# GpSimd waits for VectorE's step, and the weight remainders are rounded one piece earlier: a scan, two expert blocks and one TensorE

## The chip, the cores and the metric

One core of one Trainium2 chip runs the kernel. The metric is device time in microseconds (us); 1163.2 us is the median of three runs of the kernel before.

## What is computed

The reference, cut to what matters:

```python
f = lower_bound + (1 - lower_bound) * sigmoid(f_logit); i = 1 - f
for t in range(S):                       # S = 6080 tokens, D = 256
    h = f[:, t] * h + i[:, t] * x[:, t]; y[:, t] = h
h = y @ w_in1                            # 256 -> 2048
P = a[0] + a[1]*h + a[2]*h2 + a[3]*h3    # h2 = h*h, h3 = h2*h
Q = 1.0 + abs(b[0])*abs(h) + abs(b[1])*h2
x = (P / (Q + 1e-06)) @ w_out1           # 2048 -> 256
r = maximum(x @ w_in2, 0)
out = (r * r) @ w_out2
```

## The kernel before

Tokens lie along the free dimension. Twelve tiles: tile 0 has 448 tokens (HEAD), the others 512. A tile has eight steps (STEPS), and a step takes two chunks of 128 of the 2048 inner features; so the main loops run over n, a global step number, with t, s = divmod(n, 8). Instructions on both chunks have 896 elements per partition in tile 0 and 1024 behind it.

Every operand of a matmul is split into a part rounded to the fast float format ("hi") and a remainder ("lo"), and each product is three matmuls (hi·hi, hi·lo, lo·hi). So each tensor that is multiplied needs a rounding, on ScalarE, and a subtraction that gives the remainder, on VectorE or GpSimd.

Five instruction streams run side by side, and semaphores hold them together:

- **TensorE** (L213), step n: up1(n), down2(n-12), down1(n-2), up2(n-10), each a stage of 12 or 24 matmuls. up1 writes h1 (in tile 0 it alternates between two buffers, h1_of; later there is one, and up1(n) waits for num_done n, VectorE's last reading of it); down1(n-2) waits for g1lo_done, VectorE's end of quotient(n-2).
- **ScalarE**, step n: squares(n-11) (L320, L323, L324), linear_parts(n) (L330 and L332; L332 ends abs_done), reciprocal(n-1) (L337, L340, L342), then round_piece(EARLY + n) (L313), which rounds one of 16 pieces of the weights, then parts of the gates (L282, L284, L289). It is in order: what stands behind a waiting instruction waits too.
- **VectorE**, step n: numerator(n) (L419, L420, L422: each reads the matmul result h from PSUM and at most one tensor in SBUF), then quotient(n-1) (L430, L432, L434, L436: two inputs in SBUF each), then a part of the next tile's scan: a reciprocal (L388) at s = 0, 1, 3, 4, or a multiply and a scan (L394, L398, two SBUF inputs) at s = 5 and 6, or keep_state (L402) at s = 7. x1_rest (L407, at s = 7) and x2_rest (L412, at s = 2) stand ahead of the quotient or the numerator.
- **GpSimd**, step n: it waits for abs_done n+1, then takes the remainder of the second block's activations, L500, for n-11, then the remainder of a weight piece, lo_piece (L487), which also waits for the piece's rounding. Both read two tensors in SBUF.
- **SP** issues the transfers in order. Piece c below 8 lies in the ring wraw; pieces 8, 10, 12, 14 pass through y_sb and 9, 11, 13, 15 through wlate. At n = 7 the queue has the loads of f and x for tile 2 (load_x(2) waits for x1_rest(1) and keep_state(1), VectorE's last instruction of step 7), and behind them, at n = 8, load_piece(10), at n = 9 load_piece(11), and so on; load_piece(c) waits for w_lo of piece c-2.

The line that sets which piece is rounded in which step is `EARLY, IN_RING = 2, 8`; EARLY stands in ScalarE's stream and in GpSimd's.

Of the kernel before, what the change touches and what calls it, by code (L numbers as in the profile page):

```python
# [21 lines left out]
def build(nc, x, f_logit, lower_bound, w_in1, w_out1, a, b, w_in2, w_out2, out):  # L22
    D, S = x.shape
    FF = w_in1.shape[1]
    KD = D // P
    FC = FF // P
    STEPS = FC // GC
    TILES = -(-S // TOK)
# [11 lines left out]
    with ExitStack() as ctx:  # L40
# [3 lines left out]
        def sem(name):  # L44
            return ctx.enter_context(nc.semaphore(name))
# [44 lines left out]
        gated, scanned, carried = sem("gated"), sem("scanned"), sem("carried")  # L90
# [5 lines left out]
        g1hi_done, back_done, rest_done, g1lo_done = (sem(k) for k in ("g1hi_done", "back_done", "rest_done", "g1lo_done"))  # L96
# [7 lines left out]
        def need(eng, semaphore, count):  # L104
            if count > 0:
                eng.wait_ge(semaphore, count)

        def width(t):
            return HEAD if t == 0 else TOK

        def wide(n):
            return width(n // STEPS)
# [12 lines left out]
        def g2_wait(eng, m):  # L125
            if m >= LAST:
                eng.wait_ge(g2lo_last, m + 1 - LAST)
            else:
# [5 lines left out]
        pieces = sorted(((w, q) for w in range(4) for q in range(WQ)),  # L134
                        key=lambda p: (use_lag[p[0]] + p[1] * STEPS // WQ, p))

        EARLY, IN_RING = 2, 8

        def raw_of(c):

# [11 lines left out]
        def piece_of(c):  # L152
            w, q = pieces[c]
            hi, lo = targets[w]
            raw = raw_of(c)[0]
            if w % 2 == 0:
                cols = slice(q * FF // WQ, (q + 1) * FF // WQ)
                src = sources[w].rearrange("(k p) f -> p k f", p=P)[:, :, cols]
                return src, raw.rearrange("p (k f) -> p k f", k=KD), hi[:, :, cols], lo[:, :, cols]
            rows = slice(q * CQ, (q + 1) * CQ)  # L160
            src = sources[w].rearrange("(c p) d -> p c d", p=P)[:, rows, :]
            return src, raw.rearrange("p (c d) -> p c d", c=CQ), hi[:, rows, :], lo[:, rows, :]
# [111 lines left out]
        def _(act):  # L274
# [11 lines left out]
            def affine_gate(t, k):  # L286
                act.wait_ge(gate_recip, 2 * (KD * t + k + 1))
                g = gate_sb[:, k, 0:width(t)]
                act.activation(g, g, ACT.Identity, scale=lb_one[:, k:k + 1], bias=lb[:, k:k + 1]).then_inc(gate_ready, 1)  # L289
# [20 lines left out]
            def round_piece(c):  # L310
                _, raw, hi, _ = piece_of(c)
                act.wait_ge(raw_of(c)[1], 16 * raw_of(c)[2])
                act.activation(hi, raw, ACT.Copy).then_inc(w_hi, 1)  # L313
# [34 lines left out]
            affine_gate(0, 0)  # L348
            round_piece(1)
            affine_gate(0, 1)  # L350
            for k in range(KD):
                act.wait_ge(scanned, k + 1)
                act.activation(x1[0][:, k, 0:HEAD], hid_sb[:, k, 0:HEAD], ACT.Copy).then_inc(x1hi_first[k], 1)

            for n in range(GROUPS + LAG_DOWN2 + STEPS):
                t, s = divmod(n, STEPS)
# [125 lines left out]
        @block.gpsimd  # L482
        def _(pool):
            def lo_piece(c):
                _, raw, hi, lo = piece_of(c)
                pool.wait_ge(w_hi, c + 1)
                nc.gpsimd.tensor_tensor(lo, raw, hi.bitcast(F32), ALU.subtract).then_inc(w_lo, 1)  # L487

            for c in range(EARLY):
                lo_piece(c)  # L490
            for n in range(GROUPS):

                pool.wait_ge(abs_done, n + 1)
                m = n - LAG_RELU
                if m >= 0:
                    act2, hi, lo = relu_sb[:, :, 0:wide(m)], g2[0][:, m % 2, :, 0:wide(m)], g2[1][:, m % 2, :, 0:wide(m)]
                    need(pool, down2_done, m - 1)
                    pool.wait_ge(g2hi_done, m + 1)
                    pool.wait_ge(square_done, m + 1)
                    nc.gpsimd.tensor_tensor(lo, act2, hi.bitcast(F32), ALU.subtract).then_inc(g2lo_done, 1)  # L500
                if EARLY + n < len(pieces):
                    lo_piece(EARLY + n)


INPUTS = ("x", "f_logit", "lower_bound", "moe_w_in", "moe_w_out", "moe_a", "moe_b", "moe2_w_in", "moe2_w_out")
# [19 lines left out]
```

## Time and profile before

| | |
|---|---|
| median of three runs (1161.42, 1163.2, 1163.75) | 1163.2 us |
| the profiled execution's own time | 1163.0 us |
| its span, first to last instruction | 1161.2 us |
| TensorE busy | 1069.3 us, 92% |
| VectorE busy | 1001.3 us, 86% |
| ScalarE busy | 887.5 us, 76% |
| GpSimd busy | 243.6 us, 21% |
| chain that ended last: TensorE, VectorE | 69%, 20% |

The time of an execution is the span and 1.8 us around it. The page cuts the span into 40 slices of 29 us: TensorE stands at 2, 5, 5, 6, 7, 8, 8 tenths in the first seven and at 9 from the eighth on, VectorE at 4 and then 8 to 9 from the second on. So the first 200 us are read apart from the rest.

### The profile page before, as it was taken

To read this page: it belongs to the slowest core of one execution; us is meant where nothing else is said; L and a number is where in the kernel's file an instruction comes from. 1 tells how busy PE (TensorE), PEld (TensorE's weight loads), DVE (VectorE), ACT (ScalarE), POOL (GpSimd) and SP (SyncE) were. 2 spreads that over 40 slices of the span, in tenths; PEclk is the share of its full clock that TensorE was granted. 3 is DMA by queue.
4 is the path that set the end of the run, shared out by engine and by line. 5 is a ranking of instruction groups with operands and counts; after the bars stand their busy time and mean duration, and the time that the engine had idled before them with its cause. 6 is when DMAs were issued, how large, how long until landed. Compare 5 with 4: busy or idle time off the path is not lost.

```text
span 1161.2 us, 12060 instructions
## 1 busy us (share of the span) xinstructions
PE 1069.3 (92%) x4608; PEld 881.6 (76%) x4608; DVE 1001.3 (86%) x820; ACT 887.5 (76%) x894; POOL 243.6 (21%) x105
## 2 busy tenths in 40 slices
PE   2556788999999999999999999999999999999897
PEld 1445576888888888888888888888888888888676
DVE  4999899889989989989989989989989989887421
ACT  4665686888878878878878878878878878778454
POOL 2222241212212212212122122122122122122000
PEclk9777899999999999999999999999999999999899
DMA  6002100000000000000000000000000000000000
GB/s 220 29 2 71 55 19 19 19 17 19 19 19 19 19 19 19 19 19 19 19 19 19 19 19 19 19 19 19 19 19 19 19 19 1 1 19 1 0 19 19
DMA packets 17017, 27.84 MB, mean 24 GB/s; under 512 B 1600, under 2 KB 6464, under 8 KB 16960
## 3 DMA queue, kind: packets, MB, share of 16 engines
q1 hardware_dynamic: 16416, 26.03, 7.1%
q10 hardware_dynamic: 544, 1.05, 0.3%
q8 instruction: 36, 0.59, 0.2%
q14 instruction: 21, 0.17, 0.0%
HBM read 20.84 MB, written 6.23 MB: 23 GB/s over the span
## 4 chain that ended last, share of the span: by engine, by line
PE 69%; DVE 20%; issue 6%; ACT 4%; DMA 1%; SPq 0%; DVEq 0%; ACTq 0%
PE y L213 35%; PE h L213 34%; DVE g_hi L430 3%; DVE q_sb L432 3%; DVE p_sb L422 3%; DVE p_sb L434 2%; DVE lin_sb L419 2%; DVE g_lo L436 2%; DVE gate_sb L388 2%; ACT relu_sb L320 1%; ACT relu_sb L324 1%; ACT q_sb L332 1%; DVE x_lo L412 1%; DMA coef<-lower_bound_dram 1%; DVE hid_sb L394 0%
## 5 line engine op out<-in xcount | busy, mean ns | idle before, releaser
L500 POOL TENSOR_TENSOR g_lo<-relu_sb,g_hi 128x1024 fp32r<-128x1024 f32 (+1 forms) x85 | 204.0, 2401 | 720.5 <-ACT q_sb L332 720.5
L213 PE MATMUL y<-g_hi,wout_hi 128*128 128x512 f32 (+1 forms) x768 | 306.6, 399 | 51.5 <-DVE g_lo L436 37.0
L213 PE MATMUL h<-x_hi,win_hi 128*128 128x512 f32 (+1 forms) x768 | 301.8, 393 | 35.9 <-DVE x_lo L458 20.6
L213 PE MATMUL y<-g_lo,wout_hi 128*128 128x512 f32 (+1 forms) x768 | 303.9, 396 | 0.0
L213 PE MATMUL y<-g_hi,wout_lo 128*128 128x512 f32 (+1 forms) x768 | 303.6, 395 | 0.0
L213 PE MATMUL h<-x_lo,win_hi 128*128 128x512 f32 (+1 forms) x768 | 300.8, 392 | 0.0
L213 PE MATMUL h<-x_hi,win_lo 128*128 128x512 f32 (+1 forms) x768 | 300.2, 391 | 0.0
L320 ACT ACTIVATE relu_sb<-h 128x1024 f32<-128x1024 f32 (+1 forms) x96 | 97.9, 1020 | 189.9 <-PE h L213 183.5
L213 PEld LDWEIGHTS y<-g_hi,wout_hi 128*128 128x128 f32 x768 | 148.1, 193 | 90.1 <-issue 36.2
L213 PEld LDWEIGHTS h<-x_hi,win_hi 128*128 128x128 f32 x768 | 146.8, 191 | 67.7 <-issue 23.9
L419 DVE TENSOR_TENSOR lin_sb<-lin_sb,h 128x1024 f32<-128x1024 f32 (+1 forms) x96 | 115.7, 1205 | 79.1 <-ACT q_sb L332 79.0
L213 PEld LDWEIGHTS y<-g_hi,wout_lo 128*128 128x128 f32 x768 | 148.3, 193 | 29.9
L213 PEld LDWEIGHTS y<-g_lo,wout_hi 128*128 128x128 f32 x768 | 148.3, 193 | 28.7
L213 PEld LDWEIGHTS h<-x_hi,win_lo 128*128 128x128 f32 x768 | 146.5, 191 | 29.3
L213 PEld LDWEIGHTS h<-x_lo,win_hi 128*128 128x128 f32 x768 | 146.4, 191 | 28.7
L330 ACT ACTIVATE lin_sb<-h,coef 128x1024 f32<-128x1024 f32 (+1 forms) x96 | 113.6, 1184 | 29.3 <-PE h L213 29.2
L430 DVE SCALAR_TENSOR_TENSOR g_hi<-p_sb,coef,r_sb 128x1024 fp32r<-128x1024 f32 (+1 forms) x96 | 132.1, 1377 | 3.3 <-ACT r_sb L342 3.3
L432 DVE SCALAR_TENSOR_TENSOR q_sb<-q_sb,g_hi 128x1024 f32<-128x1024 f32 (+1 forms) x96 | 124.8, 1300 | 3.3
L434 DVE SCALAR_TENSOR_TENSOR p_sb<-p_sb,coef,q_sb 128x1024 f32<-128x1024 f32 (+1 forms) x96 | 122.3, 1274 | 3.4
L436 DVE TENSOR_TENSOR g_lo<-p_sb,r_sb 128x1024 fp32r<-128x1024 f32 (+1 forms) x96 | 118.6, 1236 | 3.3
L422 DVE SCALAR_TENSOR_TENSOR p_sb<-lin_sb,coef,h 128x1024 f32<-128x1024 f32 (+1 forms) x96 | 121.3, 1264 | 0.0
L420 DVE SCALAR_TENSOR_TENSOR q_sb<-q_sb,coef,h 128x1024 f32<-128x1024 f32 (+1 forms) x96 | 121.3, 1263 | 0.0
(42 smaller groups left out, 939.2 us busy)
## 6 DMA issues: line engine op xcount, KB each, us to landing
gate_sb<-f_logit_dram SPq DMA_DIRECT2D x22, 256.0 KB, 2.6
hid_sb<-x_dram SPq DMA_DIRECT2D x11, 512.0 KB, 3.7
out_dram<-y_sb SPq DMA_DIRECT2D x11, 512.0 KB, 2.8
wraw<-moe_w_out_dram SPq DMA_DIRECT2D x4, 512.0 KB, 7.9
wlate<-moe_w_in_dram SPq DMA_DIRECT2D x3, 512.0 KB, 5.7
y_sb<-moe_w_out_dram SPq DMA_DIRECT2D x3, 512.0 KB, 3.9
wraw<-moe_w_in_dram ACTq DMA_DIRECT2D x2, 512.0 KB, 5.9
wraw<-moe_w_in_dram SPq DMA_DIRECT2D x2, 512.0 KB, 7.9
```

The lines of the kernel that those rows point to most:

```text
L213: last = nc.tensor.matmul(dst, w[wi], m[mi], start=start and i == 0, stop=stop and i == 2)
L320: act.activation(relu, h2[:, :, 0:tok], ACT.Relu).then_inc(relu_done, 1)
L330: act.activation(lin_sb[:, :, 0:wide(n)], h, ACT.Identity, scale=a_coef[3], bias=a_coef[2]).then_inc(lin_done, 1)
L388: nc.vector.reciprocal(part, part).then_inc(gate_recip, 1)
L419: nc.vector.tensor_tensor(lin, lin, h, ALU.mult).then_inc(cubic_done, 1)
L420: nc.vector.scalar_tensor_tensor(out=q, in0=q, scalar=b0_abs, in1=h, op0=ALU.add, op1=ALU.mult).then_inc(signed_done, 1)
L422: nc.vector.scalar_tensor_tensor(out=p, in0=lin, scalar=a_coef[1], in1=h, op0=ALU.add, op1=ALU.mult).then_inc(num_done, 1)
L430: nc.vector.scalar_tensor_tensor(out=hi, in0=p, scalar=a_coef[0], in1=r, op0=ALU.add, op1=ALU.mult).then_inc(g1hi_done, 1)
L432: nc.vector.scalar_tensor_tensor(out=q, in0=q, scalar=Q_ONE, in1=hi.bitcast(F32), op0=ALU.add, op1=ALU.mult).then_inc(back_done, 1)
L434: nc.vector.scalar_tensor_tensor(out=p, in0=p, scalar=a_coef[0], in1=q, op0=ALU.add, op1=ALU.subtract).then_inc(rest_done, 1)
L436: nc.vector.tensor_tensor(lo, p, r, ALU.mult).then_inc(g1lo_done, 1)
L500: nc.gpsimd.tensor_tensor(lo, act2, hi.bitcast(F32), ALU.subtract).then_inc(g2lo_done, 1)
```

## The change

EARLY becomes 3: ScalarE rounds piece 2 before the main loop and piece n+3, not n+2, in step n. GpSimd takes the remainder of piece 2 before its loop, and piece n+2 in step n from n = 1 on, so its own slots keep their pieces. Ahead of its instructions in step n GpSimd now waits also for g1lo_done n-1 (the end of quotient(n-2), the last arithmetic of VectorE's step n-1), and where step n-1 ends with a scan (s = 5, 6), for that scan too.

```diff
-        EARLY, IN_RING = 2, 8
+        EARLY, IN_RING = 3, 8
...
             round_piece(1)
             affine_gate(0, 1)
+            round_piece(2)
             for k in range(KD):
                 act.wait_ge(scanned, k + 1)
...
                 pool.wait_ge(abs_done, n + 1)
+                need(pool, g1lo_done, n - 1)
+                t, s = divmod(n - 1, STEPS)
+                if s in (5, 6) and t + 1 < TILES:
+                    pool.wait_ge(scanned, KD * (t + 1) + s - 4)
                 m = n - LAG_RELU
...
-                if EARLY + n < len(pieces):
-                    lo_piece(EARLY + n)
+                if n and EARLY + n - 1 < len(pieces):
+                    lo_piece(EARLY + n - 1)
```

The order of instructions on TensorE, VectorE and SP is the same in both kernels. On ScalarE it changes. First place: ScalarE between the prologue's gates and the first rounding of x, before:

```order
L289 ACTIVATE gate_sb<-gate_sb,coef 128x448 [waits gate_recip]
L353 ACTIVATE x_hi<-hid_sb 128x448 [waits scanned] x2
L330 ACTIVATE lin_sb<-h,coef 128x2x448 [waits up1_done]
L332 ACTIVATE q_sb<-h,coef 128x2x448
L313 ACTIVATE wout_hi<-wraw 128x1024 [waits w_loaded2]
```

and with the change:

```order
L289 ACTIVATE gate_sb<-gate_sb,coef 128x448 [waits gate_recip]
L313 ACTIVATE wout_hi<-wraw 128x1024 [waits w_loaded2]
L354 ACTIVATE x_hi<-hid_sb 128x448 [waits scanned] x2
L330 ACTIVATE lin_sb<-h,coef 128x2x448 [waits up1_done]
L332 ACTIVATE q_sb<-h,coef 128x2x448
L313 ACTIVATE win_hi<-wraw 128x2x512 [waits w_loaded3]
```

The rounding of piece 2 (wout_hi, w_loaded2) has moved ahead of the two roundings of x and of step 0.

Second place: ScalarE at the end of step 7 and the start of step 8 (L330 with 128x1024 is linear_parts(8), the first of tile 1), before:

```order
L342 ACTIVATE r_sb<-r_sb 128x2x448 [waits ln_done]
L313 ACTIVATE win_hi<-wlate 128x2x512 [waits w_loaded5]
L282 ACTIVATE gate_sb<-gate_sb 128x512 [waits f_loaded0]
L284 ACTIVATE gate_sb<-gate_sb 128x512 [waits gate_exp]
L330 ACTIVATE lin_sb<-h,coef 128x1024 [waits num_done,up1_done]
L332 ACTIVATE q_sb<-h,coef 128x1024 [waits rest_done]
```

and with the change:

```order
L342 ACTIVATE r_sb<-r_sb 128x2x448 [waits ln_done]
L313 ACTIVATE wout_hi<-y_sb 128x1024 [waits w_loaded6]
L282 ACTIVATE gate_sb<-gate_sb 128x512 [waits f_loaded0]
L284 ACTIVATE gate_sb<-gate_sb 128x512 [waits gate_exp]
L330 ACTIVATE lin_sb<-h,coef 128x1024 [waits num_done,up1_done]
L332 ACTIVATE q_sb<-h,coef 128x1024 [waits rest_done]
```

What stood there was piece 9, through wlate; now it is piece 10, through y_sb, whose transfer SP issues behind load_x(2). It stands ahead of linear_parts(8).

Third place: GpSimd, the remainders of the pieces in steps 6 to 9, before:

```order
L487 TENSOR_TENSOR win_lo<-y_sb,win_hi 128x2x512 [waits w_hi,abs_done]
L487 TENSOR_TENSOR win_lo<-wlate,win_hi 128x2x512 [waits w_hi,abs_done]
L487 TENSOR_TENSOR wout_lo<-y_sb,wout_hi 128x1024 [waits w_hi,abs_done]
L487 TENSOR_TENSOR win_lo<-wlate,win_hi 128x2x512 [waits w_hi,abs_done]
L487 TENSOR_TENSOR wout_lo<-y_sb,wout_hi 128x1024 [waits w_hi,abs_done]
```

and with the change:

```order
L488 TENSOR_TENSOR win_lo<-y_sb,win_hi 128x2x512 [waits scanned,w_hi,g1lo_done,abs_done]
L488 TENSOR_TENSOR win_lo<-wlate,win_hi 128x2x512 [waits scanned,w_hi,g1lo_done,abs_done]
L488 TENSOR_TENSOR wout_lo<-y_sb,wout_hi 128x1024 [waits w_hi,g1lo_done,abs_done]
L488 TENSOR_TENSOR win_lo<-wlate,win_hi 128x2x512 [waits w_hi,g1lo_done,abs_done]
L488 TENSOR_TENSOR wout_lo<-y_sb,wout_hi 128x1024 [waits w_hi,g1lo_done,abs_done]
```

Nothing has moved within GpSimd there; g1lo_done, and scanned at two of them, have joined the waits.

## Rows read from the trace of the kernel before

**Rows 1.** Windows: busy us and instructions by engine, granted TensorE clock, DMA.

```profile
20.00:107.00 87.00, 50.89 (x180) 42.86 (x180) 79.26 (x63) 51.94 (x56) 19.56 (x8) 0.82 0.15 46
...
140.00:240.00 100.00, 90.31 (x397) 75.75 (x396) 90.08 (x69) 78.21 (x81) 25.79 (x12) 0.97 0.06 16
240.00:1085.00 845.00, 841.21 (x3700) 693.45 (x3699) 768.96 (x637) 696.63 (x695) 185.99 (x77) 1.00 0.05 17
```

**Rows 2.** Timeline, GpSimd and VectorE, tile 0: start, length, engine, line.

```profile
36.17 2.58 POOL L487 TENSOR_TENSOR win_lo<-wraw,win_hi 128x1024 fp32r<-128x1024 f32 x1 [5.93 <-ACT win_hi L313]
...
36.59 3.11 DVE L432 SCALAR_TENSOR_TENSOR q_sb<-q_sb,g_hi 128x896 f32<-128x896 f32 x1
...
49.27 1.09 DVE L432 SCALAR_TENSOR_TENSOR q_sb<-q_sb,g_hi 128x896 f32<-128x896 f32 x1
```

**Rows 3.** Groups by line and shape, VectorE, window 26 to 204 us.

```profile
L432 DVE SCALAR_TENSOR_TENSOR q_sb<-q_sb,g_hi 128x896 f32<-128x896 f32 x8 | 14.9, 1860 | 0.3
L430 DVE SCALAR_TENSOR_TENSOR g_hi<-p_sb,coef,r_sb 128x896 fp32r<-128x896 f32 x8 | 14.7, 1834 | 0.0
...
L430 DVE SCALAR_TENSOR_TENSOR g_hi<-p_sb,coef,r_sb 128x1024 fp32r<-128x1024 f32 x7 | 13.9, 1984 | 0.0
L436 DVE TENSOR_TENSOR g_lo<-p_sb,r_sb 128x896 fp32r<-128x896 f32 x8 | 10.8, 1348 | 0.3
L432 DVE SCALAR_TENSOR_TENSOR q_sb<-q_sb,g_hi 128x1024 f32<-128x1024 f32 x7 | 10.7, 1525 | 0.2
...
L398 DVE TENSOR_TENSOR_SCAN hid_sb<-gate_sb,coef,hid_sb 128x512 f32<-128x512 f32 x4 | 8.6, 2156 | 0.1
```

**Rows 4.** The same groups, window 206 to 1090 us.

```profile
L430 DVE SCALAR_TENSOR_TENSOR g_hi<-p_sb,coef,r_sb 128x1024 fp32r<-128x1024 f32 x81 | 103.6, 1279 | 3.3 <-ACT r_sb L342 3.3
...
L432 DVE SCALAR_TENSOR_TENSOR q_sb<-q_sb,g_hi 128x1024 f32<-128x1024 f32 x81 | 99.2, 1225 | 2.8
L419 DVE TENSOR_TENSOR lin_sb<-lin_sb,h 128x1024 f32<-128x1024 f32 x80 | 97.7, 1222 | 68.7 <-ACT q_sb L332 68.7
...
L398 DVE TENSOR_TENSOR_SCAN hid_sb<-gate_sb,coef,hid_sb 128x512 f32<-128x512 f32 x18 | 23.1, 1285 | 0.6
```

**Rows 5.** Timeline, 11 to 18 us: GpSimd, ScalarE, VectorE before the first matmul.

```profile
11.12 4.66 POOL L487 TENSOR_TENSOR win_lo<-wraw,win_hi 128x1024 fp32r<-128x1024 f32 x2 [10.68 <-ACT win_hi L313]
...
14.27 0.76 ACT L289 ACTIVATE gate_sb<-gate_sb,coef 128x448 f32<-128x448 f32 x1 [1.11 <-DVE gate_sb L388]
...
14.15 2.10 DVE L394 SCALAR_TENSOR_TENSOR hid_sb<-gate_sb,hid_sb 128x448 f32<-128x448 f32 x1
16.29 1.15 DVE L398 TENSOR_TENSOR_SCAN hid_sb<-gate_sb,coef,hid_sb 128x448 f32<-128x448 f32 x1
```

**Rows 6.** Timeline, 107 to 118 us: VectorE, SP's queue, ScalarE.

```profile
107.12 0.16 DVE L402 COPY coef<-hid_sb 128x2 f32<-128x2 f32 x1
107.33 1.22 DVE L419 TENSOR_TENSOR lin_sb<-lin_sb,h 128x1024 f32<-128x1024 f32 x1
...
107.78 0.47 SPq L166 DMA_DIRECT2D y_sb<-moe_w_out_dram  x1
...
112.72 1.06 ACT L313 ACTIVATE wout_hi<-y_sb 128x1024 fp32r<-128x1024 f32 x1 [2.60 <-DMA y_sb<-moe_w_out_dram]
...
116.32 1.10 ACT L332 ACTIVATE q_sb<-h,coef 128x1024 f32<-128x1024 f32 x1
```

**Rows 7.** Timeline, single rows of VectorE and ScalarE, tiles 0 and 1.

```profile
32.29 1.09 DVE L419 TENSOR_TENSOR lin_sb<-lin_sb,h 128x896 f32<-128x896 f32 x1 [0.53 <-ACT q_sb L332]
...
51.59 1.09 DVE L436 TENSOR_TENSOR g_lo<-p_sb,r_sb 128x896 fp32r<-128x896 f32 x1
...
58.05 1.10 ACT L330 ACTIVATE lin_sb<-h,coef 128x896 f32<-128x896 f32 x1 [1.60 <-PE h L213]
...
144.43 1.22 DVE L419 TENSOR_TENSOR lin_sb<-lin_sb,h 128x1024 f32<-128x1024 f32 x1 [3.33 <-ACT q_sb L332]
```

**Rows 8.** Waits: engine, line, released by: us in total, times, longest us.

```profile
POOL g_lo L500 <- ACT q_sb L332: 720.5, 85, 13.6
```

## The prediction

> **What bounds the kernel now.** I began with the busy shares by stretch, since one share for the whole says little here. From 240 us on TensorE is busy 841.21 of 845 us at the full granted clock [rows 1]: it is the bound there, for three quarters of the time. Between 20 and 107 us it is busy 50.89 of 87 us, and VectorE 79.26: there VectorE is the bound. Between 140 and 240 us both stand near 90 of 100 and TensorE has 9.7 us of idle time.
>
> Then the groups by line, in the two stretches apart. VectorE's quotient and scan are longer early than late: L432 on 1024 elements 1525 ns against 1225, L430 1984 against 1279, the scan L398 2156 against 1285 [rows 3, 4]. The timeline says why: GpSimd's L487 runs from 36.17 to 38.75, and L432, begun at 36.59, ends 0.95 us behind it, at 39.70; the same instruction takes 1.09 us when GpSimd stands still [rows 2]. So a VectorE instruction with both inputs in SBUF is held while GpSimd subtracts. L419, which reads PSUM and one SBUF tensor, is not: from 206 us on GpSimd's L500 starts with it every time and L419 takes 1222 ns throughout [rows 4]. What is to be seen: the loss comes from where GpSimd's work falls in VectorE's step, and it falls badly only before about 200 us.
>
> **What the change takes away.** GpSimd now starts with the numerator (L419, L420, L422, some 3.1 us in tile 0 and 3.6 behind it), and its 2.4 us fit. For that its piece must be rounded by then, hence the rounding one step earlier. In tile 0 the quotient's stretch is 8 × (1.860 - 1.09) + 8 × (1.834 - 1.14) + 8 × (1.348 - 1.09) = 6.2 + 5.5 + 2.1 = 13.8 us [rows 2, 3, 7], 1.14 being seven eighths of 1279 ns and a little fixed cost [rows 4]. The three terms are eight stretches, one each in steps 1 to 8; the one of L436 stands in step 8, so steps 1 to 7 hold 11.7. Behind tile 0 it is 7 × 0.705 + 7 × 0.300 + 4 × 0.871 = 4.9 + 2.1 + 3.5 = 10.5 us [rows 3, 4]. In all 24 us of VectorE, in 15 steps.
>
> **The sum, along the path, against the profiled execution** (1163.0 us, a span of 1161.2 and 1.8 around it, 0.2 below the median).
>
> *Start, +2.0.* GpSimd's first two pieces end at 15.78, and L394 is held by them: 2.10 us [rows 5]. ScalarE is free at 15.03 and now rounds piece 2 (1.06 us, as in [rows 6]), to 16.1. GpSimd follows at once, 2.4 us, to 18.5. The scan L398 stands at 16.29, so it is late by a hair, held, and ends at 18.5 + 0.95 = 19.45, not 17.44. Everything, the first matmul included, hangs on that scan. Bounds: 0 if GpSimd comes second and never meets a scan, 2.9 if it catches both.
>
> The Trainium skill (SBUF — State Buffer, § Who interferes with whom) calls the shared port an exclusive lock, for which issue order, not the shape of the operation, decides who blocks; by it the outcome of this 0.2 us race gives 0 or the full price, which is the rival "scan first" below. That it holds for the whole instruction agrees with L432 here, 3.11 us.
>
> *Steps 1 to 7, -11.7, and +1.0 given back.* VectorE runs from 32.29 to 107.28 [rows 6, 7], 75.0 us for seven steps; without the stretches 63.3, or 9.04 a step. What is late next: from the end of L436 two TensorE stages run and then L330, 58.05 - 52.68 = 5.4 us, and L330, L332 and the handover another 2.1: a loop of 7.5 us per step at the full clock [rows 7]. At half the clock the two stages would cost up to 4.9 more. The granted clock of 0.82 is half speed for 36% of the time [rows 1], so the loop has 7.5 + 0.36 × 4.9 = 9.3 us on average. That is about VectorE's 9.04, and mostly hidden in single steps: I take 1.0 us of seven steps, bounds 0 and 5.3 (six steps of up to 0.9 more).
>
> *The end of step 7, +10.2.* This is the new wait. Piece 10's transfer is issued by SP behind load_x(2), which waits for VectorE's last instruction of step 7: L402 ends at 107.28, the issue stands at 107.78, the rounding starts at 112.72, having waited for the transfer [rows 6]. So it can't start before 5.4 us after VectorE's end of step 7. Before, it stood behind step 8's linear_parts; now ahead of it, and ScalarE is in order. From its start to the end of the next L332 ScalarE needs 117.42 - 112.72 = 4.7 us and 0.1 to VectorE [rows 6]. VectorE, which went on after 0.05 us, now stands for 5.4 + 4.8 = 10.2. Queued behind it: L330 and L332 of step 8, VectorE's numerator(8), GpSimd, and up1(9). Bounds: 9.2 (a transfer 1 us shorter) to 12.6 (one as slow as the first ones, some 2.4 more).
>
> To the start of step 8: +2.0 - 11.7 + 1.0 + 10.2 = +1.5.
>
> *Steps 8 to 10, -2.* They last from 107.33 to 144.43 [rows 6, 7], with stretches of 2.1, 1.4 and 0.9 us. h1 has one buffer now, so the loop is numerator 3.6, up1, L330 and L332 2.3: with up1 at half clock after the long stand some 11, against 11.7 for step 8. Step 10 ends with VectorE waiting 3.33 us for ScalarE [rows 7]: nothing is won. I take 0.7 + 1.3 + 0; bounds 0 and 4.
>
> *Steps 11 to 18, -8.* Of the 10.5 us behind tile 0, steps 9 and 10 had 2.3, so VectorE's stretches here are 8.2 us. TensorE's idle time is 9.7 us, and 0.97 of the clock is 6 us at half speed, some 2.6 us of it lost work [rows 1], so 12.3 us can be won at most. In steps 11 to 13 GpSimd has two instructions, 4.5 us together, of which one still catches L430 by about 1 us; the handovers between tiles stay, about 2.5 us. I take 8, bounds 5 and 11.
>
> *From there on, 0.* GpSimd is released by L332 in 85 of 85 cases [rows 8] and L419 starts with it, behind a wait of its own [rows 4]: VectorE's former step is already over, the new waits pass. What they would cost if VectorE were late: nothing reads L500's result until down2 a step later.
>
> Sum: +1.5 - 2 - 8 = -8.5, so 1163.0 - 8.5 = **1154.5 us**. All bounds at once would give 1145 and 1166, the end where less is paid back and more waited for.
>
> **Rivals.**
> - *Forecast*, 1154.5: 62%.
> - *Scan first*: VectorE wins the race at 16.1 to 16.3 and GpSimd slips between; the start costs nothing, 1152.5. 10%; for it, that the two starts are only 0.2 us apart; against it, that GpSimd would meet the next multiply instead.
> - *TensorE takes VectorE's place in steps 2 to 7* at half the clock: 1.0 becomes 5.3, and half of steps 8 to 10 goes: 1154.5 + 4.3 + 1 = 1160. 10%. For it, the clock of 0.82; against, that shorter gaps leave the clock higher.
> - *Piece 10 holds nobody*, because its transfer lands early: -8.5 - 10.2, with some 2 taken by the next wait: 1146.5. 5%; SP's row is against it.
> - *The hold is not paid back* (slower): GpSimd's remainders were not what TensorE waited for behind step 8, as up1, ScalarE and the numerator form the loop. Then the last two terms are 0 and the start of step 8 decides: 1163.0 + 1.5 = 1164.5, and with a transfer as slow as the first ones 1166.9. It turns slower once the hold exceeds 10.2 by as much as is not returned. 8%; against it, 1.3 to 2.1 us of stretch in each of steps 11 to 15.
> - *Held again*: pieces 11 to 15 are rounded a step earlier too. Each is loaded behind GpSimd's piece two before it; that ends 2.4 to 4.6 us into a step, the transfer takes 5, and ScalarE comes to it over 13 us in. If it were late each time, 5 × 5 us: 1180. 2%.
> - *No effect*: GpSimd's subtraction isn't what stretches VectorE, or it stretches the numerator as much. Then +2.0 and +10.2 stay: some 1170. 3%; L419's 1222 ns speak against it.
>
> **The numbers.** A measurement of this kernel tells about 0.2%, 2.3 us, from no change. Faster by more: the forecast, scan first, piece 10 and most of the half clock, 84%. Within: some of the half clock and of the hold not paid back, 8%. Slower: 8%. The range takes in the bounds of start, hold and steps 11 to 18 and the half-clock case: 1149.0 to 1160.0.
>
> **What would show it.** In the changed profile: the scan near 16.3 takes 3.1 us, and the first matmul is 2 us later; in steps 1 to 7 no quotient instruction over 1.2 us, steps of about 9.1; ScalarE's L313 of piece 10 behind a wait for the transfer, and VectorE idle for 10 us near 99 to 109 us; TensorE idle under 5 us between 140 and 240; steps of the same length behind it. A quotient still stretched, no idle time at step 8, or TensorE as idle behind 140 us as before would prove me wrong.

## The result and the profile after

The changed kernel takes 1153.87 us (median of four runs, 1152.62 to 1154.61); beside it the kernel before took 1163.05. The ratio is 0.9917, 95% interval 0.9901 to 0.9934. The forecast was 1154.5, within 1149.0 to 1160.0. The profiled execution has a span of 1151.7 us, against 1161.2: 9.5 us less. The kernel before was measured again beside the experiments, 36 runs from 1159.26 to 1164.44 us with medians of 1161.54, 1161.65 and 1160.04; against these the change is worth 6 to 8 us, so 9.2 is the upper end.

Windows of the changed kernel, as in [rows 1] (busy us by engine: TensorE, its loads, VectorE, ScalarE, GpSimd; then the granted clock):

```profile
20.00:98.00 78.00, 49.91 (x180) 42.17 (x180) 69.84 (x66) 48.65 (x53) 16.80 (x7) 0.85 0.18 54
98.00:140.00 42.00, 24.54 (x82) 19.12 (x82) 29.50 (x26) 24.44 (x27) 7.12 (x3) 0.75 0.24 75
```

```profile
140.00:240.00 100.00, 96.79 (x441) 82.32 (x441) 92.26 (x76) 85.53 (x89) 27.77 (x13) 1.00 0.07 21
```

Seen: between 140 and 240 us TensorE stands idle 3.2 us, where it was 9.7, and its clock is full. Between 98 and 140 us it is idle for 17.5.

Groups by line and shape of VectorE, window 26 to 196 us of the changed kernel; lines have moved by one, so L431 answers to L430, L433 to L432, L437 to L436 and L399 to L398:

```profile
L431 DVE SCALAR_TENSOR_TENSOR g_hi<-p_sb,coef,r_sb 128x1024 fp32r<-128x1024 f32 x7 | 9.7, 1384 | 0.0
...
L431 DVE SCALAR_TENSOR_TENSOR g_hi<-p_sb,coef,r_sb 128x896 fp32r<-128x896 f32 x8 | 9.2, 1145 | 0.0
...
L433 DVE SCALAR_TENSOR_TENSOR q_sb<-q_sb,g_hi 128x896 f32<-128x896 f32 x8 | 8.7, 1092 | 0.3
L437 DVE TENSOR_TENSOR g_lo<-p_sb,r_sb 128x896 fp32r<-128x896 f32 x8 | 8.7, 1092 | 0.3
L433 DVE SCALAR_TENSOR_TENSOR q_sb<-q_sb,g_hi 128x1024 f32<-128x1024 f32 x7 | 8.6, 1225 | 0.2
...
L399 DVE TENSOR_TENSOR_SCAN hid_sb<-gate_sb,coef,hid_sb 128x512 f32<-128x512 f32 x4 | 5.1, 1284 | 0.1
```

A stretch is what an instruction takes beyond its own time because it is held. Beside [rows 3] every stretch in this window is gone but one: L431's 1384 ns on average of seven is a single instruction held, in step 11, where GpSimd has two subtractions (2.02 us instead of 1.28).

The timeline of VectorE in the changed kernel, the rows that carry the sum (a step starts with its L420, which answers to L419):

```profile
16.71 3.11 DVE L399 TENSOR_TENSOR_SCAN hid_sb<-gate_sb,coef,hid_sb 128x448 f32<-128x448 f32 x1
...
34.78 1.09 DVE L420 TENSOR_TENSOR lin_sb<-lin_sb,h 128x896 f32<-128x896 f32 x1 [0.53 <-ACT q_sb L332]
...
98.09 0.16 DVE L403 COPY coef<-hid_sb 128x2 f32<-128x2 f32 x1
108.23 1.22 DVE L420 TENSOR_TENSOR lin_sb<-lin_sb,h 128x1024 f32<-128x1024 f32 x1 [9.97 <-ACT q_sb L332]
...
143.25 1.22 DVE L420 TENSOR_TENSOR lin_sb<-lin_sb,h 128x1024 f32<-128x1024 f32 x1 [4.64 <-ACT q_sb L332]
...
228.30 1.22 DVE L420 TENSOR_TENSOR lin_sb<-lin_sb,h 128x1024 f32<-128x1024 f32 x1 [2.57 <-ACT q_sb L332]
```

and ScalarE in the same kernel at the end of step 7:

```profile
92.49 0.95 ACT L342 ACTIVATE r_sb<-r_sb 128x896 f32<-128x896 f32 x1
103.79 1.06 ACT L313 ACTIVATE wout_hi<-y_sb 128x1024 fp32r<-128x1024 f32 x1 [10.35 <-DMA y_sb<-moe_w_out_dram]
```

Read with [rows 5] to [rows 7], the steps of the sum come out so (the start of step 19's L419 before is this row of the kernel before):

```profile
239.63 1.22 DVE L419 TENSOR_TENSOR lin_sb<-lin_sb,h 128x1024 f32<-128x1024 f32 x1 [2.52 <-ACT q_sb L332]
```

| part | before | changed | difference | forecast |
|---|---|---|---|---|
| start of L419, step 1 | 32.29 | 34.78 | +2.5 | +2.0 |
| from there to the end of step 7 | 75.0 | 63.5 | -11.5 | -10.7 |
| stand before step 8 | 0.05 | 9.97 | +9.9 | +10.2 |
| steps 8 to 10 | 37.1 | 35.0 | -2.1 | -2 |
| steps 11 to 18 | 95.2 | 85.1 | -10.1 | -8 |
| step 19 to the end | 921.6 | 923.4 | +1.8 | 0 |
| sum | | | -9.5 | -8.5 |

The forecast had the last row at 0. Until step 95, the last one, starts, the changed kernel stays 11.2 us ahead; the rest is lost in the tail, from the start of step 95 on. The two windows, of the kernel before:

```profile
1072.22:1161.20 88.98, 75.82 (x313) 60.52 (x311) 28.08 (x23) 42.46 (x42) 2.40 (x1) 0.94 0.03 12
```

and of the changed one:

```profile
1061.01:1151.70 90.69, 77.47 (x313) 61.92 (x311) 28.07 (x23) 42.57 (x42) 2.39 (x1) 0.91 0.03 12
```

The same 313 matmul records, VectorE and ScalarE busy for the same time, but 1.7 us longer at a granted clock of 0.91 instead of 0.94. The stage behind L413's last handover runs at full clock in the kernel before and at half in the changed one; over the whole tail 15 matmuls start 0.43 us apart (half clock) before and 24 with the change, where the others start 0.23 apart. The window over it before:

```profile
1106.60:1109.60 3.00, 2.91 (x13) 2.42 (x14) 1.17 (x2) 0.00 (x0) 0.00 (x0) 1.00 0.00 0
```

and in the changed kernel:

```profile
1095.50:1100.90 5.40, 5.37 (x13) 4.21 (x14) 1.11 (x1) 0.00 (x0) 0.00 (x0) 0.50 0.00 0
```

### The profile page after: what moved, and what is told of

Its sections match the earlier page's. It is cut to its first block, busy times and chain, and to the rows that moved or that the text cites. A ratio compares the mean times of both kernels' runs of the same rounds, so it can differ in the third digit from the quotient of the medians.

```text
span 1151.7 us, 12083 instructions
## 1 busy us (share of the span) xinstructions
PE 1066.3 (93%) x4608; PEld 879.7 (76%) x4608; DVE 979.7 (85%) x820; ACT 887.1 (77%) x894; POOL 241.5 (21%) x105
## 4 chain that ended last, share of the span: by engine, by line
PE 69%; DVE 18%; issue 6%; ACT 5%; DMA 1%; SPq 0%; DVEq 0%; ACTq 0%
PE y L213 35%; PE h L213 35%; DVE p_sb L423 2%; DVE p_sb L435 2%; DVE lin_sb L420 2%; DVE g_hi L431 2%; DVE q_sb L433 2%; DVE gate_sb L389 2%; DVE g_lo L437 2%; ACT q_sb L332 1%; ACT relu_sb L320 1%; ACT relu_sb L324 1%; DVE x_lo L413 1%; DMA coef<-lower_bound_dram 1%; ACT lin_sb L330 0%
## 5 line engine op out<-in xcount | busy, mean ns | idle before, releaser
L420 DVE TENSOR_TENSOR lin_sb<-lin_sb,h 128x1024 f32<-128x1024 f32 (+1 forms) x96 | 115.7, 1205 | 89.0 <-ACT q_sb L332 89.0
L330 ACT ACTIVATE lin_sb<-h,coef 128x1024 f32<-128x1024 f32 (+1 forms) x96 | 113.7, 1184 | 22.8 <-PE h L213 22.7
L431 DVE SCALAR_TENSOR_TENSOR g_hi<-p_sb,coef,r_sb 128x1024 fp32r<-128x1024 f32 (+1 forms) x96 | 122.4, 1275 | 3.3 <-ACT r_sb L342 3.3
L435 DVE SCALAR_TENSOR_TENSOR p_sb<-p_sb,coef,q_sb 128x1024 f32<-128x1024 f32 (+1 forms) x96 | 122.3, 1274 | 3.4
L423 DVE SCALAR_TENSOR_TENSOR p_sb<-lin_sb,coef,h 128x1024 f32<-128x1024 f32 (+1 forms) x96 | 121.2, 1263 | 0.0
L421 DVE SCALAR_TENSOR_TENSOR q_sb<-q_sb,coef,h 128x1024 f32<-128x1024 f32 (+1 forms) x96 | 121.2, 1263 | 0.0
L437 DVE TENSOR_TENSOR g_lo<-p_sb,r_sb 128x1024 fp32r<-128x1024 f32 (+1 forms) x96 | 116.6, 1214 | 3.3
L433 DVE SCALAR_TENSOR_TENSOR q_sb<-q_sb,g_hi 128x1024 f32<-128x1024 f32 (+1 forms) x96 | 116.5, 1214 | 3.3
```

The lines of the kernel that those rows point to most:

```text
L330: act.activation(lin_sb[:, :, 0:wide(n)], h, ACT.Identity, scale=a_coef[3], bias=a_coef[2]).then_inc(lin_done, 1)
L420: nc.vector.tensor_tensor(lin, lin, h, ALU.mult).then_inc(cubic_done, 1)
L421: nc.vector.scalar_tensor_tensor(out=q, in0=q, scalar=b0_abs, in1=h, op0=ALU.add, op1=ALU.mult).then_inc(signed_done, 1)
L423: nc.vector.scalar_tensor_tensor(out=p, in0=lin, scalar=a_coef[1], in1=h, op0=ALU.add, op1=ALU.mult).then_inc(num_done, 1)
L431: nc.vector.scalar_tensor_tensor(out=hi, in0=p, scalar=a_coef[0], in1=r, op0=ALU.add, op1=ALU.mult).then_inc(g1hi_done, 1)
L433: nc.vector.scalar_tensor_tensor(out=q, in0=q, scalar=Q_ONE, in1=hi.bitcast(F32), op0=ALU.add, op1=ALU.mult).then_inc(back_done, 1)
```

## The experiments

What the change moves is the rounding of the pieces; their remainders keep their steps, but for that of piece 2. The theory: the time lies in where GpSimd's subtraction falls in VectorE's step. The change wins what it moves off the two-input instructions and pays twice, at the first scan and at piece 10. The rivals: that early rounding, or the wait as such, is what gains; that the hold at step 8 was covered or was given back; that the early stretches have another cause. Edits are against the kernel named; kernels e1 to e4, e5 to e8, and e9 and e10 were each measured beside runs of the kernel before (medians 1161.54, 1161.65 and 1160.04).

**e1, the waits alone.** The kernel before, with

```diff
                 pool.wait_ge(abs_done, n + 1)
+                need(pool, g1lo_done, n - 1)
+                t, s = divmod(n - 1, STEPS)
+                if s in (5, 6) and t + 1 < TILES:
+                    pool.wait_ge(scanned, KD * (t + 1) + s - 4)
```

> The kernel before with GpSimd's new waits alone; the pieces are rounded where they were. Theory (the time lies in where GpSimd's subtraction falls in VectorE's step): each piece still waits for its own step's rounding, which ends beside the quotient, so all stretches of L430, L432 and L436 stay; only the two scans at 178.8 and 191.0 us (3.03 and 3.02 us) are freed, up to 3.5 us. 1160 us, ratio 0.996 to 1.0. Rival one (the wait itself gives the order that helps): close to the changed kernel, 1154. Rival two (the wait holds TensorE somewhere): above 1164.

Measured 1156.54 us, ratio 0.9963 (0.9948 to 0.9977). The quotients keep their stretches (3.11 us for L432 at 37.40, 2.61 for L430 at 47.46) and the two late scans are free, in its timeline:

```profile
180.75 1.28 DVE L398 TENSOR_TENSOR_SCAN hid_sb<-gate_sb,coef,hid_sb 128x512 f32<-128x512 f32 x1
...
191.21 1.28 DVE L398 TENSOR_TENSOR_SCAN hid_sb<-gate_sb,coef,hid_sb 128x512 f32<-128x512 f32 x1
```

The mechanism is the expected one, the size above what I had given it, 3.5 us at most: it is 4.3 us by the ratio and 5.0 by the medians. From step 13 to step 19 this kernel takes 65.2 us where the kernel before takes 71.4, so 6.2 us come back for 3.5 of stretch. TensorE there waits 0.98 us for L407 and not 2.71, and the stage behind that wait no longer runs at half clock. Ahead of step 13 the traced execution is 2.0 us later than that of the kernel before: 0.8 stand at step 1, and L419 of step 8 waits 1.26 us. So 4.2 us are left from step 19 on.

**e2, early rounding alone.** The changed kernel without the four lines of e1.

> The changed kernel without the new waits: pieces rounded one step earlier, GpSimd starts when L332 ends. Theory: in tile 0 L332 is released by L434, so it ends about when L436 does; GpSimd then starts in the tail of the step before. Where it meets a two-input instruction (L436, or the multiply and scan at steps 5, 6 and 13, 14) that one is held for up to 2 us. Much of the start and all of the hold at step 7 stay as costs. So between the two kernels, 1157 to 1162. Rival (earlier rounding is what gains, the waits are harmless): 1154, as the changed kernel.

Measured 1159.49, ratio 0.9971 (0.9956 to 0.9986). Its scans in steps 5 and 6:

```profile
78.78 3.29 DVE L399 TENSOR_TENSOR_SCAN hid_sb<-gate_sb,coef,hid_sb 128x512 f32<-128x512 f32 x1
...
90.31 3.28 DVE L399 TENSOR_TENSOR_SCAN hid_sb<-gate_sb,coef,hid_sb 128x512 f32<-128x512 f32 x1
```

and GpSimd ahead of each:

```profile
78.14 2.85 POOL L488 TENSOR_TENSOR win_lo<-y_sb,win_hi 128x1024 fp32r<-128x1024 f32 x1 [6.82 <-ACT q_sb L332]
89.67 2.84 POOL L488 TENSOR_TENSOR win_lo<-wlate,win_hi 128x1024 fp32r<-128x1024 f32 x1 [8.67 <-ACT q_sb L332]
```

All quotients but one are free here, which I had not expected: GpSimd is never early enough to meet L437, as L332 is released by L435 and ends when L437 does. Only the four scans are held. So the two waits of the change are not alike, which called for e9 and e10.

**e9, the scan waits only.** The changed kernel without `need(pool, g1lo_done, n - 1)`.

> The changed kernel without its wait on g1lo_done; the waits on the scans stay. Theory: in e2's trace, with no new wait at all, GpSimd starts 0.1 us or less from where the changed kernel has it in all steps but 6, 7, 14 and 15, as L332 ends when VectorE's step does, so this wait delays nothing and only the scan waits matter: as the changed kernel within its spread, 1152.5 to 1155. Rival (the wait on the quotient holds GpSimd off L436): nearer to e2, 1157 to 1160.

Measured 1153.39, ratio 0.9934 (0.991 to 0.9957), which is the changed kernel's time within the spread. **e10, the quotient wait only**, without the three lines on the scans:

> The changed kernel without its waits on the scans; the wait on g1lo_done stays. Theory: the four scans are held again, 2 us each in steps 5 and 6 and 1.8 each in steps 13 and 14, nothing else changes: as e2, 1157 to 1161. Rival (the scans' stretch is not on the path): 1152.5 to 1155, as the changed kernel.

Measured 1159.99, ratio 0.999 (0.9977 to 1.0003). Its scans take 3.29, 3.28, 3.22 and 3.02 us, much as in e2. So the wait for the quotient (g1lo_done) does nothing that can be measured, and the waits on the scans are worth 6.6 us by the medians, by the four early steps in which they hold GpSimd back from one. In the traces step 95 starts 8.65 us earlier in e9 than in e10; the tail behind it takes 2.35 back. Without the waits on the scans the change ends level with the kernel before (e10) or 0.3% below it (e2).

**e3, the hold alone.** The kernel before, with piece 10 rounded at the end of step 7:

```diff
-                if EARLY + n < len(pieces):
+                if EARLY + n < len(pieces) and n != STEPS:
                     round_piece(EARLY + n)
+                if n == STEPS - 1:
+                    round_piece(EARLY + STEPS)
```

> The kernel before with one thing moved: ScalarE rounds piece 10 at the end of step 7, not of step 8. Theory: ScalarE stands before linear_parts(8) until the transfer lands, VectorE idles 10 us before its L419 of step 8, and nothing in steps 8 to 18 gives it back by itself since the stretches stay: 1163 + 8 to 10, 1171 to 1173. Rival (the hold is hidden, or is returned by VectorE's slack later): within 3 us of the kernel before.

Measured 1169.97, ratio 1.0073 (1.005 to 1.0096). VectorE at the start of step 8:

```profile
107.39 0.16 DVE L404 COPY coef<-hid_sb 128x2 f32<-128x2 f32 x1
117.63 1.22 DVE L421 TENSOR_TENSOR lin_sb<-lin_sb,h 128x1024 f32<-128x1024 f32 x1 [10.08 <-ACT q_sb L332]
```

10.08 us of idle time, and 8.4 us in the total (medians): the cost stands by itself, some 1.6 us returned. In the traces this kernel is 10.3 us behind the kernel before at step 8, 10.7 at step 13 and 8.0 at step 19, so what comes back does so between steps 13 and 19.

**e4, piece 10 loaded ahead of step 7's loads.** The changed kernel, with SP's late pieces one step earlier:

```diff
-                if n >= STEPS and IN_RING + 2 + n - STEPS < len(pieces):
-                    load_piece(sp, IN_RING + 2 + n - STEPS)
+                if n >= STEPS - 1 and IN_RING + 3 + n - STEPS < len(pieces):
+                    load_piece(sp, IN_RING + 3 + n - STEPS)
```

> The changed kernel, with SP issuing each late piece one step earlier, so that piece 10's transfer goes ahead of the loads of f and x at step 7 instead of behind them. Theory: the hold of 10 us at step 8 goes; its place is taken by VectorE's own step or by up1, so 7 to 9 us of it come off the total: 1145 to 1147. Rival (the hold was covered by what bounds TensorE from step 8 on): 1152 to 1154, as the changed kernel.

Measured 1144.9, ratio 0.9853 (0.9833 to 0.9873). That is 9.0 us below the changed kernel by the medians and 7.4 by the two ratios; in its trace step 95 starts 9.2 us earlier. SP issues the transfer at 82.34 us instead of 98.75, and ScalarE finds it landed:

```profile
93.10 1.04 ACT L313 ACTIVATE wout_hi<-y_sb 128x1024 fp32r<-128x1024 f32 x1
...
98.13 1.21 ACT L330 ACTIVATE lin_sb<-h,coef 128x1024 f32<-128x1024 f32 x1 [2.81 <-PE h L213]
```

What took the hold's place is in the second row: ScalarE waits 2.81 us for up1(8), a stage that took 4.4 us there, mostly at half clock. VectorE waits 2.43 us and not 9.97.

**e5 and e6, the start.** The changed kernel, with piece 2's remainder in step 0's slot (e5), and piece 1's behind the first x as well (e6):

```diff
-            for c in range(EARLY):
-                lo_piece(c)
+            lo_piece(0)
+            pool.wait_ge(x1lo_ready, 1)
+            lo_piece(1)
...
-                if n and EARLY + n - 1 < len(pieces):
+                if EARLY + n - 1 < len(pieces):
```

(e5 has `for c in range(EARLY - 1)` in place of the three added lines.)

> The changed kernel, but GpSimd takes piece 2's remainder in step 0, not before the loop. Theory: the first scan is no longer held (1.15 us, not 3.11), the first matmul comes 2.0 us earlier, and as VectorE bounds the first steps all of it reaches step 7; behind it the hold moves with it. 1.5 to 2.5 us off the changed kernel: 1151.5 to 1152.5. Rival (TensorE or a transfer sets the start): no difference.

> As e5, and the remainder of piece 1 waits until the first x is rounded, so that the first multiply is held only by piece 0's subtraction. Theory: another 1 to 1.5 us off, 1150 to 1151.5. Rival (the first multiply waits for its gate or x anyway): as e5.

Measured 1152.17 (0.9921, 0.9905 to 0.9936) and 1150.66 (0.9905, 0.9885 to 0.9925). The ratios do not tell e5 from the changed kernel (0.9917), nor surely e6 from e5; the medians lie 1.7 and another 1.5 us lower, and the traces bear that out. In e5 the scan at 16.25 us takes 1.15 us, and steps 1, 8, 11, 19 and 95 start 1.5 to 2.0 us earlier than in the changed kernel, 0.46 of it from an earlier start of the reciprocals. In e6 the first multiply takes 0.56 us, not 2.11, and step 95 starts another 1.3 us earlier.

**e7, all three edits.**

> e4 and e6 together. Theory: the two costs are apart and add: 10 to 12 us off the changed kernel, 1141 to 1144. Rival (the second cost hides the first): 1145 to 1147, as e4.

Measured 1138.84, ratio 0.9816 (0.9793 to 0.9839). By the medians that is 15.0 us below the changed kernel, where the parts give 9.0 + 3.2 = 12.2 and the forecast was 10 to 12; by the two ratios it is 11.7. The traces give 1151.7 - 1136.7 = 15.0. Step 95 starts at 1061.01 in the changed kernel and at 1048.32 here, 12.7 earlier, which is the sum of the parts there, 9.2 in e4 and 3.0 in e6, within 0.6; the other 2.3 lie behind it, in the tail.

**e8, GpSimd behind the numerator in every step.** The changed kernel, with

```diff
                 need(pool, g1lo_done, n - 1)
+                pool.wait_ge(num_done, n + 1)
```

> The changed kernel, with GpSimd waiting also for the end of the numerator of its own step, so that its subtraction starts with the quotient in all 96 steps. Theory (the lock): each L430 beside it takes 3.3 to 3.5 us, not 1.28; VectorE's step of 10.3 us on average grows to 12.4 and takes the bound from TensorE's 10.9: 1154 + 85 x 1.5 to 2.2, 1280 to 1340. Rival (the early stretches came from something else of tile 0, such as the transfers of the weights or ScalarE's roundings): L430 stays at 1.28, and the total within 5 us of the changed kernel.

Measured 1315.29 us (one run). Groups of VectorE from 240 to 1200 us:

```profile
L433 DVE SCALAR_TENSOR_TENSOR q_sb<-q_sb,g_hi 128x1024 f32<-128x1024 f32 x76 | 231.5, 3046 | 2.6
L431 DVE SCALAR_TENSOR_TENSOR g_hi<-p_sb,coef,r_sb 128x1024 fp32r<-128x1024 f32 x76 | 116.6, 1534 | 0.0
...
L435 DVE SCALAR_TENSOR_TENSOR p_sb<-p_sb,coef,q_sb 128x1024 f32<-128x1024 f32 x76 | 97.7, 1285 | 2.7
L420 DVE TENSOR_TENSOR lin_sb<-lin_sb,h 128x1024 f32<-128x1024 f32 x76 | 92.3, 1215 | 34.2 <-ACT q_sb L332 33.2
```

The total is as forecast, the place is not: L431 starts a moment before GpSimd (at 508.46 and 508.76 us in one step), so it keeps its time in 67 of the 76, and L433 behind it is held, 3046 ns on average against 1225. In the other nine, one in each tile, L408 stands ahead of L431, and L431 is held, 3.42 us. GpSimd pays too, 244.16 us for 76 instructions, 3.2 us each and not 2.4. This is the cover's worth: the steady state hides GpSimd's work only because it starts with the numerator, in the kernel before as well.

## Why the prediction was right, and where it was off

*What bounds it, and the stretches.* Shown: the stretches go where GpSimd moves off them (the groups above), come back where it meets the scans (e2, e10), and appear in the steady state when it is put there (e8). L420 and L421, with one SBUF input, keep their time beside GpSimd: none of the 88 of each that overlap it in the changed kernel takes over 1.22 and 1.28 us. (In e8 L420 runs when GpSimd stands still.) The prediction counts 15 steps with a stretch and names one in each of steps 11 to 15; there are 15 stretches in 14 steps, 1 to 14, and step 15 has none. The sum of 24 us is right.

*Start.* The 0.2 us race went as forecast: GpSimd at 16.47, the scan at 16.71 and 3.11 us long. Of the +2.5, 0.4 belong to a later arrival of the coefficients in that execution (the reciprocals start at 10.28 and not 9.87), which leaves 2.1 beside a forecast of 2.0. Not all of that comes back in e5: its scan is 1.96 us shorter, but its first stage runs 12 of 24 matmuls at half clock where the changed kernel's runs 9, and so step 1 starts 1.5 us earlier when the reciprocals' start is taken out.

*Steps 1 to 7.* The -11.7 is there, the 1.0 given back is not: only step 3 waits, 0.15 us. The loop through TensorE was estimated with the mean clock of the kernel before, 0.82; it is 0.85 up to 98 us, and the half-clock stages fell in steps that had slack. That rival is refuted for these steps.

*The hold.* Forecast 10.2 us of idle time, measured 9.97, its cost confirmed alone (e3) and by its removal (e4). This is the step that a reader of the diff would miss: an edit that moves a rounding by one step moved it past the wait for VectorE's own end of step 7, two queues away, on SP.

*Steps 8 to 10.* The sum was right (-2.1), its parts less so: -1.2 in step 8, -1.3 in step 9 and +0.4 in step 10, for a forecast of -0.7, -1.3 and 0.

*Steps 11 to 18.* The mis-sized term: -10.1 for -8. Of the 12.3 us that could be won, 10.1 were: TensorE is idle 3.2 us and never at half clock between 140 and 240 us. Its waits in the changed kernel from 135 to 240 us (engine, line, released by: us, times, longest):

```profile
PE y L213 <- DVE x_lo L413: 1.1, 1, 1.1
PE h L213 <- DVE p_sb L423: 0.9, 1, 0.9
PE h L213 <- DVE x_lo L408: 0.8, 1, 0.8
PE y L213 <- DVE g_lo L437: 0.4, 1, 0.4
```

The handovers between tiles (L408, L413) take 1.9 us, where I had left 2.5, and step 11 takes 1.3 (L423, L437); nothing else is left, and no clock is lost, which I had not dared to count in full. e1 shows the same from the other side: freeing two scans gave 6.2 us for 3.5 of stretch, since the half-clock stage behind them went too.

*From there on, 0.* This step failed: +1.8 in the profiled execution, 1.7 of it behind step 95's start. That the total came within 1.0 us of the forecast is in part luck: the errors of the last two terms, -2.1 and +1.8, cancelled. Without the tail the kernel would have been 11.3 us shorter, 2.8 beyond the forecast, if still inside its range.

*That the new waits pass.* Right for the quotient wait in all steps (e9), and the rows behind 240 us are the same in both kernels. What the forecast didn't separate is that one of the two waits is idle and the other worth 6.6 us in the total.

*The rivals.* Scan first, held again and no effect did not happen, by the rows above. The one that ended slower, the hold not paid back, had half of it right: e3 shows that the hold alone is not returned by slack. It was outweighed, not hidden, by the stretches that went in steps 8 to 14.

The Trainium skill (SBUF — State Buffer, § Who interferes with whom) says that the issue order decides who blocks. e8 shows it: with the two starting within a moment of each other, VectorE's L431 went first, GpSimd stretched to 3.2 us, and VectorE's next two-input instruction was held in its turn.

## What to carry to other kernels

Where GpSimd reads SBUF, place its work beside VectorE instructions that read PSUM or a single SBUF tensor, and look at the pairs in the timeline: in this kernel some 24 us of VectorE's early time hung on that placement, and 160 us of the total when it was spoilt in every step (e8). When a step is moved one slot earlier on an in-order engine, list what it waits for, and ask on which queue that is issued and behind which wait: here 10 us came from a transfer queued behind a load that waited for VectorE. A compound change should be taken apart: the wait for the quotient did nothing, and its two costs, once seen, were cheap to remove (1138.84 us).

## What the runs showed that was not expected

The tail has two lengths. From the start of step 95 to the end the same instructions took 88.1 to 89.0 us in the profiled executions of the kernel before, e1, e2, e3, e4, e7 and e10, and 90.7 to 90.8 in those of the changed kernel, e5, e6 and e9 (e8 took 89.8). The length goes with the matmuls that start 0.43 us apart, at half clock: 12 to 15 in each of the short tails, 23 or 24 in each of the long ones, at 0.2 us each. They do not lie in one place. Behind the same 2.6 us of idle time the changed kernel ran a whole stage of 12 at half clock, e9 six of them, the kernel before none. What decides between the two was not settled, and it makes 2 us, a fifth of the effect that was to be measured. Nor is it shown that the length belongs to the kernel: there is one trace of each, and executions of one kernel differ by more, e4's from 1142.39 (the traced one) to 1146.13 us, e2's from 1155.4 to 1161.06.
